# The first pair's k loaded on a second queue, and its running sums spread over the partitions in two parts

## The edit

`load` becomes `load_on`, which takes the queue. For pair 0, k is issued from ScalarE's queue, behind the identity; SyncE's queue issues only q. For pair 0 the spread load of the running sums is issued in two parts for each head: the first 256 columns, which signal `cb_first`, and the other 320, which signal `cb_in[0]`. GpSimd waits for `cb_first` before the first bias tile, and for `cb_in[0]` before the third query tile (t = 2). Other pairs are loaded as they were.

```diff
+    cb_first = sem("cb_first")
...
+        def load_on(queue, buf, src, i, done):
+            for h in range(2):
+                queue.dma_start(buf[:, 0:END, HD * h:HD * (h + 1)],
+                                src[i, 0:FULL, h, :].rearrange("(t p) d -> p t d", p=P)).then_inc(done, 16)
+            queue.dma_start(buf[0:LAST, END, :].rearrange("p (h d) -> p h d", h=2), src[i, FULL:SEQ, :, :]).then_inc(done, 16)
+
...
                 load(q_raw[i % 2], q_pair, i, qk_in[i % 2])
-                load(k_raw[i % 2], k_pair, i, qk_in[i % 2])
+                if i:
+                    load(k_raw[i % 2], k_pair, i, qk_in[i % 2])
...
-                for h in range(2):
-                    sp.dma_start(cum_bc[i % 2][:, h, :], cum_dram[2 * i + h:2 * i + h + 1, :].to_broadcast([P, SEQ])).then_inc(cb_in[i % 2], 16)
+                for start, end, done in ((0, 2 * P, cb_first), (2 * P, SEQ, cb_in[0])) if i == 0 else ((0, SEQ, cb_in[i % 2]),):
+                    for h in range(2):
+                        sp.dma_start(cum_bc[i % 2][:, h, start:end],
+                                     cum_dram[2 * i + h:2 * i + h + 1, start:end].to_broadcast([P, end - start])).then_inc(done, 16)
...
             for i in range(PAIRS):
-                pool.wait_ge(cb_in[i % 2], 32 * (i // 2 + 1))
+                if i == 0:
+                    pool.wait_ge(cb_first, 32)
                 for t in range(NT):
+                    if t == (0 if i else 2):
+                        pool.wait_ge(cb_in[i % 2], 32 * (i // 2 + 1))
...
             act.dma_start(ident, tables_in[:, 0:P]).then_inc(ident_in, 16)
+            load_on(act, k_raw[0], k_pair, 0, qk_in[0])
```

More of the change, by code:

```diff
@@ L171, in load @@
             def load(buf, src, i, done):
-                for h in range(2):
-                    sp.dma_start(buf[:, 0:END, HD * h:HD * (h + 1)],
-                                 src[i, 0:FULL, h, :].rearrange("(t p) d -> p t d", p=P)).then_inc(done, 16)
-                sp.dma_start(buf[0:LAST, END, :].rearrange("p (h d) -> p h d", h=2), src[i, FULL:SEQ, :, :]).then_inc(done, 16)
+                load_on(sp, buf, src, i, done)
             def load_qk(i):
```

## The computation

```python
cum = np.cumsum(np.maximum(s, 0.0), axis=-1)
bias = -(cum[:, :, :, None] - cum[:, :, None, :])
scores = np.where(causal, -1e9, scale * q @ k.T + np.minimum(bias, 0.0))
attn = softmax(scores);  x = attn @ v
# expert layer: each token goes to one of 8 experts (chosen by gates, or kept from the token before)
out[b, s] = p[e] * (np.maximum(x[b, s] @ w1[e], 0.0) @ w2[e])
# mixer
u = x + (x.T @ U @ V).T
y = u + np.maximum(u @ w_ch1, 0.0) @ w_ch2
```

## Baseline

| what | value |
|---|---|
| median of 3 runs | 1011.76 us (1010.41 to 1013.35) |
| the profiled execution's own time | 1011.43 us |
| its span in the profile | 1009.6 us |
| TensorE busy (matmuls) | 986.5 us, 98% |
| VectorE busy | 423.0 us, 42% |
| ScalarE busy | 297.2 us, 29% |
| GpSimd busy | 365.5 us, 36% |
| first 13 us: TensorE, VectorE, GpSimd busy | 4.84, 7.33, 1.65 us |
| 30 to 60 us: TensorE, VectorE, ScalarE, GpSimd busy | 30.00, 22.55, 22.34, 26.71 us |

### Its profile

How to read it: one execution, slowest core, us unless ns; L and a number is a source line. 1 busy time by engine, 2 the same in 40 slices (tenths; PEclk the granted TensorE clock), 3 DMA queues, 4 the chain that set the end, 5 groups by cost and what they waited for, 6 DMA issues and landing times.

```text
span 1009.6 us, 16113 instructions
## 1 busy us (share of the span) xinstructions
PE 986.5 (98%) x5719; PEld 794.2 (79%) x5719; DVE 423.0 (42%) x1015; ACT 297.2 (29%) x694; POOL 365.5 (36%) x514
## 2 busy tenths in 40 slices
PE   5999999989999999999999989999999999999998
PEld 3777777777878777777787779888888888888887
DVE  5777777756444444444444445321122112122111
ACT  3777777751203331223100036311101111111010
POOL 4887777713777774557200034210010001000000
PEclk9999999998999999999999999999999999999999
DMA  7787666413485554446102361010020002001001
GB/s 169 178 221 183 165 145 174 114 39 96 155 276 162 173 185 130 128 136 180 63 21 96 113 214 38 12 53 0 1 84 1 1 1 84 1 1 43 0 1 43
DMA packets 119393, 97.84 MB, mean 97 GB/s; under 512 B 83762, under 2 KB 86195, under 8 KB 119316
## 3 DMA queue, kind: packets, MB, share of 16 engines
q1 hardware_dynamic: 99604, 54.45, 19.4%
q10 hardware_dynamic: 16272, 29.43, 9.7%
q0 software_dynamic: 3440, 12.91, 4.2%
HBM read 79.52 MB, written 17.54 MB: 96 GB/s over the span
## 4 chain that ended last, share of the span: by engine, by line
PE 75%; DVE 1%; DMA 1%; issue 0%; ACT 0%; POOLq 0%
PE ps_hm L1496 19%; PE ps_ym L1512 15%; PE ps_h L1158 14%; PE ps_y L1168 13%; PE ps_z L1512 4%; PE ps_t L1210 2%; PE ps_z L1200 2%; PE ps_x L1131 1%; PE ps_ut L1482 1%; PE ps_prob L833 1%; PE ps_x L1168 1%; PE ps_prob L827 0%; DMA x<-ys_dram,slot_flat 0%; PE ps_u L1473 0%; PE ps_tok L855 0%; DVE x L1378 0%
## 5 line engine op out<-in xcount | busy, mean ns | idle before, releaser
L967 POOL TENSOR_TENSOR weights<-xw_raw,weights 128x512 fp32r<-128x512 f32 x112 | 143.4, 1291 | 68.6 <-ACT weights L1028 67.5
L1396 DVE SCALAR_TENSOR_TENSOR hT_lo<-ps_hm,hT_hi 128x512 fp32r<-128x512 f32 (+1 forms) x80 | 51.0, 638 | 250.4 <-ACT hT_hi L1451 250.4
L1451 ACT ACTIVATE hT_hi<-ps_hm 128x512 fp32r<-128x512 f32 (+1 forms) x80 | 44.4, 555 | 295.4 <-PE ps_hm L1496 295.3
L1028 ACT CAST weights<-xw_raw 128x512 fp32r<-128x512 f32 x112 | 68.9, 620 | 190.3 <-DMA xw_raw<-in_w 112.8
L1168 PE MATMUL ps_y<-weights,hidT_hi 128*128 (+1 forms) x384 | 123.0, 402 | 0.0
L1317 POOL DMA_INDIRECT x<-ys_dram,slot_flat x18 | 17.1, 950 | 289.5 <-DMA out_y<-x 182.7
L1496 PE MATMUL ps_hm<-uT_hi,wa_hi 128*128 128x512 f32 (+1 forms) x320 | 119.5, 373 | 0.4 <-DVE wa_lo L1353 0.4
L1496 PE MATMUL ps_hm<-uT_hi,wa_lo 128*128 128x512 f32 (+1 forms) x320 | 117.9, 368 | 0.0
L1496 PE MATMUL ps_hm<-uT_lo,wa_hi 128*128 128x512 f32 (+1 forms) x320 | 117.8, 368 | 0.0
L1158 PE MATMUL ps_h<-weights,xT_hi 128*128 (+1 forms) x400 | 113.3, 425 | 0.9 <-DVE xT_hi L1076 0.9
L1158 PEld LDWEIGHTS ps_h<-weights,xT_hi 128*128 128x128 f32 x400 | 73.6, 189 | 26.3 <-issue 12.0
(11 more groups left out here) (213 smaller groups left out, 1648.0 us busy)
## 6 DMA issues: line engine op xcount, KB each, us to landing
xw_raw<-in_w ACTq DMA_DIRECT2D x112, 256.0 KB, 2.8
cum_bc<-cum_dram SPq DMA_DIRECT2D x32, 288.0 KB, 3.8
ys_dram<-ys SPq DMA_DIRECT2D x25, 256.0 KB, 3.1
out_y<-x SPq DMA_DIRECT2D x18, 256.0 KB, 2.1
q_raw<-in_q SPq DMA_DIRECT2D x32, 128.0 KB, 2.5
k_raw<-in_k SPq DMA_DIRECT2D x32, 128.0 KB, 2.6
v_raw<-in_v SPq DMA_DIRECT2D x32, 128.0 KB, 3.4
pre_raw<-in_w SPq DMA_DIRECT2D x16, 256.0 KB, 3.9
```

What stands on the lines that cost most here:

```text
L967: nc.gpsimd.tensor_tensor(piece(rank, p, 1), w_raw[(k - 1) % RAW], piece(rank, p, 0), ALU.subtract).then_inc(raw_used, 1)
L1028: nc.scalar.copy(piece(rank, p, 0), w_raw[k % RAW]).then_inc(w_rounded, 1)
L1396: nc.vector.scalar_tensor_tensor(hT_lo[g % RING][:, 0:w], ps_h[g % 2][:, 0:w], 0.0, hT_hi[g % RING][:, 0:w], ALU.max, ALU.subtract).then_i ...
L1451: nc.scalar.activation(hT_hi[g % RING][:, 0:w], ps_h[g % 2][:, 0:w], ACT.Relu).then_inc(h_hi_done, 1)
```

## On the chip

Run time stayed within half a per cent, down by 0.23%.

The kernel with the change took 1010.43 us (median of 12 runs, 1007.92 to 1012.59) against 1012.66 us for the kernel before (median of 12 runs in the same series, 1010.41 to 1014.43). The ratio is 0.9977, with a 95% interval from 0.9967 to 0.9986: about 2.3 us less, between 1.4 and 3.3. The profiled execution took 1010.47 us, its span was 1008.7 us, against 1009.6 us before.

What follows compares the result with a forecast made beforehand. It took the start to be bound by the chain from running sums to GpSimd's first bias tile. 0.45 + 1.2 = 1.65 us, less a little, about 1.5 us off 1011.76 us, gave 1010.2 us (1008.5 to 1012.0, 8 in 10).

Steps and rivals of the forecast that it cites:

- The start shift survives nearly whole: From attention to the end: the earlier start is handed on, 1.65 us less a little, about 1.5 us of 1011.76 us.
- Store of the sums 0.45 us earlier: SyncE's queue, first 13 us: without k's issues the running sums are stored sooner, about 0.45 us saved.
- The first part lands 1.2 us sooner: Pair 0's spread load: the first part carries 128 KB a head instead of 288 KB, about 1.2 us saved.
- What stands ahead moves forward by about 1 us: VectorE before its first bias tile: q, k and gate weights land earlier, so work ahead of its clearing's end moves about 1 us.
- Pair 1's loads have slack: SyncE's queue: two added issues, about 0.8 us, delay the loads of pair 1 and the first v, which have slack.

## Looking back

### Why the prediction was right

The forecast was 1010.2 us (1008.5 to 1012.0), 1.5 us below the kernel before, most likely within 0.3%. Measured were 1010.43 us against 1012.66 us. Three comparisons of the same kernel gave ratios of 0.9977, 0.9975 and 0.9989, mean 0.9980, or 2.0 us; the forecast of 1.5 us lies within each interval, a little low. Part of the close agreement of the two absolute times is luck: the forecast counted down from 1011.76 us, and in the series of the result the kernel before stood 0.9 us higher. And the range of 3.5 us also held 1011.76 us, which is no change at all; what bears the prediction out is the trace and the two kernels with the tile held back.

**The main cause.** The kernel ends earlier because GpSimd's first bias tile starts 1.75 us earlier (12.10 to 10.35 us; 10.38 and 10.39 us in two repeats), and all that follows is pushed from there. With the whole change in place and only that tile held back by 1.69 us of clears, so that it started at 12.04 us, the kernel took 1011.42 us against 1011.13 us for the kernel before (ratio 0.9996, 0.9983 to 1.0009) and 1010.19 us for the whole change beside it. That difference of 1.23 us becomes 1.36 us (standard error 0.27) when the spans are brought to one mean granted clock by a fitted line of 0.68 us per 0.001, for 1.65 us that the tile was later. Held back by 6.93 us of clears it took 1015.71 us, 6.66 us more than the whole change for a tile that was 7.16 us later.

**The start shift survives nearly whole: right.** The prediction said that attention hands its start on to routing and experts, which have no times of their own. What shows it is the tile held back by 7.16 us, of which 6.66 us reached the end. The traces alone do not show it: GpSimd's lead over the kernel before was 1.8, 1.7 and 1.8 us at 30 us in three executions of the changed kernel, and 1.35, 1.99 and 0.93 us at the end of attention, because single pairs slip by some 0.4 us in some executions. A change of the first 12 us of a 1012 us kernel in which TensorE is 98% busy can still be worth its full length, since TensorE has gaps at the start: 4.84 us busy in the first 13 us before, 5.44 us after.

**Store of the sums 0.45 us earlier: right.** The gate weights held SyncE's queue until 5.40 us while the running sums were ready at 4.97 us; now the store is issued at 4.98 us, 0.47 us earlier. With k's load moved alone, the first bias tile started at 11.68 us, 0.42 us earlier, and the kernel took 1010.26 us against 1011.47 us (ratio 0.9991, 0.9978 to 1.0003).

**The first part lands 1.2 us sooner: too high for the split by itself.** The size was taken from the loads of k, which carry the same 128 KB in 2.6 us by the median of the whole kernel, against 3.8 us for whole rows. With the split alone the tile was released 4.08 us after the spread's first issue, against 4.88 us before: 0.8 us. The medians from issue to landing in the first 13 us say the same: 3.9 us for whole rows before, 3.1 us for the first parts. In the whole change the tile starts 3.70 us after that issue, 1.18 us sooner than before. The two parts shift the start by 0.42 and 0.81 us singly and by 1.75 us together. Where the other 0.5 us come from was not isolated. It need not be an effect of the moved k: by the landing events in the traces, the first part was complete 3.43 to 3.77 us after the first issue in five executions of kernels with the whole change, and 3.86 us after it in the one execution with the split alone.

**What stands ahead moves forward by about 1 us: wrong.** q, k and the gate weights were to land earlier, and VectorE's clearing to move by 1 us. TensorE's first transpose, which waits until both q and k are in, moved from 6.55 to 6.30 us and the clearing from 10.63 to 10.38 us, 0.25 us both. k's last issue on ScalarE's queue ended at 2.99 us instead of 4.77 us on SyncE's, 1.8 us earlier, but the landing of q and k together gained only 0.25 us. From 2.3 to 5.2 us the DMA engines moved 234 GB/s instead of 180, with a busy share of 1.17 instead of 0.78 (the share adds up the times of packets, so it can pass 1): the earlier issues met busier engines. The Trainium skill, DMA: Bandwidth & Descriptors, section on queues, rings and completion order, says that SyncE and ScalarE each own one ring on each of the same 16 DMA engines, not engines of their own. That fits these rows, though no run here counts how far the loads of q and k delayed each other. The miss did not cost the forecast: VectorE, held by its clearing until 11.81 us, took its first tile only 1.17 us earlier, but GpSimd worked on without waiting for it and kept its 1.8 us.

**A limit that was not named.** The prediction named the transfer and VectorE's clearing, not the turned sums, which GpSimd also waits for. They were ready at 10.41 us before and 10.15 us after, and the profile names them as the releaser of the first bias tile now. As a cap they cost next to nothing here: by the landing events the first part was complete at 10.12 us, and in two repeats at 10.07 us with the turned sums ready at 10.19 and 10.21 us. But a still faster transfer would bring no more.

**Pair 1's loads have slack: right.** The two added issues were to delay the loads of pair 1 and the first v without cost. SyncE issues pair 1's q at 8.46 us instead of 8.07 us, and GpSimd's first tile of pair 1 starts at 20.12 us instead of 21.91 us with no wait for a transfer. The second part of the spread was in time too: GpSimd reached the third query tile at 13.45 us without a wait. Later, between 30 and 205 us, the profiled execution waited 2.4 us for spread sums instead of 0.3 us, but two repeats did not wait for them at all, so this is not shown to come from the change.

**What stays open.** The measured falls spread from 1.1 to 2.5 us around the 1.7 us of the start. With the whole change in place and the tile back at 12.04 us, the kernel lies 0.39 us (standard error 0.23) under the kernel before at equal clock. So a further effect of up to some 0.8 us, apart from the start of the first bias tile, is neither shown nor excluded. In particular it is open whether the earlier issue order or the earlier scores bring something of their own.

### What to carry to other kernels

In a kernel whose stages push each other without idle time, a shift at the head is worth nearly its length in us (6.66 of 7.16 us here), and the row to move is the one that releases the first work of the busiest chain. Moving an issue to a second queue frees the first queue's time in full (the next load was issued 1.83 us earlier here), but the data may land hardly earlier (0.25 us here). When several inputs release one instruction, write down the time of each: as soon as the last is earlier, the next one limits.

### What the runs showed of the hardware that was not expected

The same binary crosses attention at slightly different paces: from the first to the last weight piece it took 188.65, 187.92 and 189.03 us in three profiled executions of the changed kernel, and 188.19 us in the kernel before. That is up to 1.1 us, more than half of this change's effect. A large part of the difference is made of steps of about 0.4 us at single pairs (137.78 to 152.41 us against 137.90 to 152.15 us); what triggers one was not settled.

A broadcast load of 128 KB was not as quick as a plain load of the same size, where both came from SyncE's queue with the split alone: 3.1 us from issue to landing against 2.6 us for k, as medians of the first 13 us. With k on the other queue as well the gap nearly closed (3.0 against 2.9 us for the k loads of SyncE's queue), so the size alone does not set the time; what the other transfers in flight add was not separated.

The mean granted clock of an execution ranged from 0.992 to 0.998 without any change of the kernel (23 executions of the kernel before), and the span grew by about 0.68 us for each 0.001 that it was lower. That is up to 4 us, more than twice this change's effect.
